# Splitting the values product of attention units over two tiles of a software pipeline

### Which function is being tuned?

```python
for e in range(E):
    q, k, v = x @ wq[e], x @ wk[e], x @ wv[e]
    scores = scale * (q @ k.transpose(0, 2, 1))
    scores = np.where(causal, -1e9, scores)
    scores = scores - scores.max(-1, keepdims=True)
    a = np.exp(scores)
    a /= a.sum(-1, keepdims=True) + 1e-09
    ye = a @ v @ wo[e]
    out += (weight of expert e for each token) * ye
...
return x + np.maximum(layer_norm(x) @ w_ch1, 0.0) @ w_ch2
```

### What was edited?

The step "values" now carries a half: the first half of the keys of unit u is multiplied in tile 2u + 2, the second in tile 2u + 3, into the same PSUM bank. ScalarE's copy goes with the second half, VectorE's reciprocals of the row sums with the first. The turning back and the weighing move from tile 2u + 3 to tile 2u + 4; that of unit 10 comes after the last tile. In the MLP's beginning, the last unit's two halves and its turning back lie behind the first, second and third up product. The norm steps begin one tile later.

```diff
-    NORM_FROM, NORM_THIN = 2 * E + 3, 4 * E
+    NORM_FROM, NORM_THIN = 2 * E + 4, 4 * E + 1
...
-        last = [("values", n // 2 - 1)] if n % 2 == 0 and n >= 2 else []
+        last = [("values", n - 2)] if n >= 2 else []
         if n >= 4 * E - 2:
             MIXTURE += last
             last = []
         if n + 2 < TILES:
             MIXTURE.append(("exp", n + 2))
         MIXTURE += norm[1] + last
-        if n % 2 == 1 and n >= 3:
-            MIXTURE.append(("back", n // 2 - 1))
+        if n % 2 == 0 and n >= 4:
+            MIXTURE.append(("back", n // 2 - 2))
+    MIXTURE.append(("back", UNITS - 2))
...
-        order = [("up", 0), ("values", UNITS - 1), ("up", 1), ("back", UNITS - 1), ("up", 2)]
+        order = [("up", 0), ("values", TILES - 2), ("up", 1), ("values", TILES - 1), ("up", 2), ("back", UNITS - 1)]
...
-                elif step == "values":
-                    u = n
+                elif step == "values" and n % 2 == 1:
+                    u = n // 2
                     act.wait_ge(s["av_done"], b * UNITS + u + 1)
...
-                elif step == "values":
-
-                    u = n
+                elif step == "values" and n % 2 == 0:
+
+                    u = n // 2
                     cols = rs[:, 2 * u:2 * u + 2]
...
                 elif step == "values":
-                    u = n
+                    u, half = n // 2, n % 2
                     e, last_j = tile_at(2 * u + 1)
-                    pe.wait_ge(s["pt_lo"], b * PTN + PT_LAST[2 * u + 1])
-                    if u > 0:
-                        pe.wait_ge(s["ot_done"], b * UNITS + u)
-                    for j in range(last_j + 1):
+                    if half == 0:
+                        pe.wait_ge(s["pt_lo"], b * PTN + PT_LAST[2 * u + 1])
+                        if u > 0:
+                            pe.wait_ge(s["ot_done"], b * UNITS + u)
+                    mid = (last_j + 1) // 2
+                    for j in range(mid) if half == 0 else range(mid, last_j + 1):
                         lo_col = P if j == last_j else 0
                         for a in (HI, LO):
                             ins = mm(psum[:, B_AV, lo_col:2 * P], vh[:, j, e, :, :].rearrange("p a d -> p (a d)"),
                                      probs_t[:, u % 2, a, j, lo_col:2 * P],
                                      start=j == 0 and a == HI, stop=j == last_j and a == LO)
-                    ins.then_inc(s["av_done"], 1)
+                    if half == 1:
+                        ins.then_inc(s["av_done"], 1)
```

### Where does the old version spend its time?

The page is one execution under the profiler, slowest core; times in us unless marked ns, Lnnn a source line. Parts: engine busy times, 40 slices in busy tenths (PEclk is TensorE's granted clock), DMA queues, the critical chain, the costliest instruction groups (busy, mean ns, idle before and its releaser), DMA issues.

```text
span 806.7 us, 17958 instructions
## 1 busy us (share of the span) xinstructions
PE 736.4 (91%) x6512; PEld 684.9 (85%) x6512; DVE 500.6 (62%) x1425; ACT 285.2 (35%) x725; POOL 112.9 (14%) x152
## 2 busy tenths in 40 slices
PE   4768898999998989999999989899999989999994
PEld 4658797999897878899989879799989988889994
DVE  4974887446764688536676478744676568844221
ACT  0123576221111576432111367622111247732110
POOL 5979450010000000000000000001000000000000
PEclk9988999999999999999999999999999999999998
DMA  9995000005353300003355400000532030000000
GB/s 141 164 291 112 2 2 2 2 20 79 61 80 63 80 1 2 1 1 60 59 81 74 107 2 2 2 2 20 79 61 41 21 79 1 2 2 1 20 21 20
DMA packets 119681, 37.48 MB, mean 46 GB/s; under 512 B 114896, under 2 KB 114912, under 8 KB 119584
## 3 DMA queue, kind: packets, MB, share of 16 engines
q1 hardware_dynamic: 112288, 24.78, 20.4%
q0 software_dynamic: 4128, 11.03, 4.4%
q10 hardware_dynamic: 3168, 0.39, 0.5%
HBM read 25.17 MB, written 4.72 MB: 37 GB/s over the span
## 4 chain that ended last, share of the span: by engine, by line
PE 70%; DVE 10%; issue 6%; POOL 5%; ACT 5%; DMA 2%; SPq 1%; DVEq 0%; ACTq 0%; POOLq 0%
PE psum L1060 19%; PE psum L1073 18%; PE psum L953 6%; PE psum L1002 4%; PE psum L956 3%; PE psum L990 3%; PE psum L1033 3%; PE psum L892 2%; PE psum L908 2%; DVE x_all L641 2%; DVE nm L759 2%; PE psum L872 2%; POOL raw L358 2%; ACT x_all L529 2%; DVE qk L641 1%
## 5 line engine op out<-in xcount | busy, mean ns | idle before, releaser
L1060 PE MATMUL psum<-qk,w 128*128 128x256 f32 x1296 | 184.4, 286 | 0.0
L1073 PE MATMUL psum<-w,qk 128*128 128x384 f32 x864 | 179.6, 344 | 0.2
L1060 PEld LDWEIGHTS psum<-qk,w 128*128 128x128 f32 x1296 | 168.5, 188 | 3.3 <-issue 1.2
L1073 PEld LDWEIGHTS psum<-w,qk 128*128 128x128 f32 x864 | 145.0, 188 | 4.0 <-issue 2.9
L820 DVE SCALAR_TENSOR_TENSOR qk<-psum,qk 128x256 fp32r<-128x256 f32 x144 | 60.9, 423 | 140.8 <-ACT qk L602 138.2
L602 ACT ACTIVATE qk<-psum 128x256 fp32r<-128x256 f32 x144 | 55.2, 384 | 248.0 <-PE psum L1060 248.0
L529 ACT ACTIVATE x_all<-psum 128x512 fp32r<-128x512 f32 (+3 forms) x152 | 65.8, 455 | 97.5 <-PE psum L920 65.5
L641 DVE TENSOR_TENSOR x_all<-psum,x_all 128x512 fp32r<-128x512 f32 (+3 forms) x152 | 75.2, 508 | 22.7 <-ACT x_all L529 20.9
L641 DVE TENSOR_TENSOR qk<-psum,qk 64x384 fp32r<-64x384 f32 (+1 forms) x88 | 48.9, 556 | 44.4 <-ACT qk L529 43.3
L564 ACT ACTIVATE fs<-psum,nm 128x640 f32<-128x640 f32 (+2 forms) x96 | 60.9, 634 | 27.0 <-DVE nm L759 26.1
L990 PE MATMUL psum<-ident,fs 128*128 128x128 f32 x336 | 55.4, 282 | 10.1 <-DVE x_all L641 5.5
(11 more groups left out here) (123 smaller groups left out, 1029.1 us busy)
## 6 DMA issues: line engine op xcount, KB each, us to landing
q_swap<-qk SPq DMA_DIRECT2D x32, 192.0 KB, 3.5
ld<-in_alpha_dram SPq DMA_DIRECT2D x24, 192.0 KB, 3.2
ld<-in_q_dram SPq DMA_DIRECT2D x24, 192.0 KB, 3.9
ld<-in_k_dram SPq DMA_DIRECT2D x24, 192.0 KB, 4.6
w_in<-in_moe_w_ch_dram POOLq DMA_DIRECT2D x6, 768.0 KB, 10.4
out_dram<-x_wide POOLq DMA_DIRECT2D x24, 192.0 KB, 2.3
ldv<-in_v_dram SPq DMA_DIRECT2D x22, 96.0 KB, 4.3
ldv<-in_v_dram SPq DMA_DIRECT2D x22, 64.0 KB, 3.6
```

What stands on the lines that cost most here:

```text
L1060: ins = mm(bank(B_UP[m % 2], MT), w1[:, wa, kt, f * P:(f + 1) * P], xnt[:, xa, kt, c0:c0 + MT], start=kt == 0 and wa == xa == HI, stop=kt ...
L1073: ins = mm(bank(B_ACC[t], DM), hid(m)[:, ha, t * P:(t + 1) * P], w2[:, wa, f, :], start=f == 0 and ha == wa == HI, stop=f == FT - 1 and wa ...
```

### What were the times without the change?

| | |
|---|---|
| time, median of 3 runs | 808.43 us (808.38 to 808.83) |
| the profiled execution | 808.5 us, span 806.7 us, mean granted TensorE clock 0.985 |
| TensorE (PE) busy | 736.4 us, 91% |
| VectorE (DVE) busy | 500.6 us, 62% |
| ScalarE (ACT) busy | 285.2 us, 35% |
| chain that ended last | PE 70%, DVE 10%, ACT 5% |
| second batch's stretch 280 to 335 us | PE 48.92, DVE 44.68, ACT 37.58 us busy of 55.00 |

### Faster or slower?

The kernel now needs 3.2% more time.

The changed kernel took 835.98 us (median of 4 runs, 833.75 to 840.18) against 808.63 us (808.38 to 809.38) before: a ratio of 1.0319, 95% interval 1.0284 to 1.0355. It is slower by 27 us. The profiled execution took 837.61 us, its span is 835.7 us, and the mean granted clock of TensorE is 0.960 where it was 0.985; in the other three executions of the changed kernel it was 0.961 to 0.971.

The account below looks back on a forecast made before the run. The prediction took the mixture stage as bound by TensorE, with short waits for VectorE's low parts. 7 us won less 5.6 us given back made it 1.4 us faster: 806.6 us, range 803.0 to 811.5.

Parts of the forecast that it names:

- Some 7 us come off TensorE's short waits: Mixture stage: product between turnings covers waits for VectorE's low parts, 4.6 of 5.5 us (turning), 2.5 of 5.6 (values product).
- The end: End of each mixture: first down product waits for the last weighing, losing 1.1 us a batch, 4.4 us over the batches.
- The turning back of the last unit but one: Late in each mixture: it loses the turning that stood between, some 0.3 us a batch, 1.2 us in all.
- The strongest rival named: Mixture gaps are VectorE's own backlog and only move, so 5.6 us stay unpaid: 813 us; chance of slower 0.25.

### Why was the prediction wrong?

The forecast was 806.6 us, 803.0 to 811.5, with faster as the likeliest; the kernel took 835.98 us against 808.63. The main cause of the measured outcome, with about half of the loss, is TensorE's clock: the rearranged norm steps leave TensorE idle for 1.4 to 1.5 us in one late tile of each batch, and in three of four batches the granted clock then falls from 1.00 to 0.50 (2.4 to 1.2 GHz), for 10 us in one and 13.7 us in two. Ten products that nothing reads, put into that one gap with the rest of the change kept, held the clock at 1.00 behind it and brought the ratio from 1.0319 to 1.0170. In the profile, the first three batches' mixtures and ends together take 13.6 us more than three times the last batch's, in which the clock held there, after the kernel before's own spread of 0.3 us is taken off. The other half is not the clock; it is lost at 1.00 too.

The 29.0 us of span add up as follows: 13.6 us where the clock fell; 4.4 us at the mixtures' ends at full clock (5.5 against 4.4 us, four times); 3.2 us in the mixtures at full clock (49.4 against 48.6 us, four times); 6.8 us in the MLP; 1.0 us in the projections.

- **"Some 7 us come off TensorE's short waits": this is the step that failed.** The forecast counted 4.6 us off the turning's waits for VectorE and 2.5 us off the values product's. Over the whole run the turning's fell by 1.5 us, from 5.5 to 4.0; the values product's rose from 5.6 to 6.5 us, and 3.1 us of waiting for ScalarE's copy came on top. A mixture at full clock became 0.8 us longer, where 1.75 us a batch had been counted as won. The forecast took the waits one by one and held each to be covered by the product that was moved in front of it, and looked at TensorE's order only. The turning back and the weighing moved from the odd to the even tile, and with them 0.59 us of VectorE came ahead of the odd tile's row maximum and low part. With the product left whole, the weighing late and the norm steps in their old places a mixture at full clock took 53.5 us, 4.9 more than before, and the kernel 840.08 us (ratio 1.0331); with the product split it took 51.5 us and the kernel 830.62 us (ratio 1.0242); with the norm steps a tile later too, which is the change, 49.4 us. So the split does win about 2 us a batch, as was thought, but against a loss of the same change. That VectorE's order is how the weighing does its harm is read from the timeline and was not tried by itself.
- **The norm steps were left out of the sum.** That they begin a tile later puts about 1.0 us of statistics at the head of an odd tile, ahead of the low part that the next values product wants. In the kernel before with only this shift TensorE idles 1.67 us there, and that kernel is slower by 0.84% (0.57 to 1.11%). The shift also costs in the MLP: 4.6 us in that run, of which 3.0 us are new waits of a down product for VectorE, and with it undone in the changed kernel the MLP is back at 426.1 us against 426.2. Of the change's 6.8 us in the MLP the other 2.2 us lie almost wholly in longer idle time ahead of the second and third batch's projections (1.98 and 2.06 us against 0.99 and 1.03 in that run); why stays open. The shift is not all loss: at full clock it took a mixture with late weighing from 51.5 to 49.4 us. With the norm steps in their old places the first turning of a finished chunk waits 0.76 us for that weighing, and the values product up to 1.41 us for ScalarE's copy; in the changed kernel the first wait is gone and the second is 0.32 us at most.
- **The lower clock was not considered.** The waits of the kernel before, 0.6 us at most inside the running mixture and 1.2 us at its start, had left it at 1.00 from the second batch on. Seven microseconds of gaps were traded as if one of 1.5 us cost what three of 0.5 cost. The Trainium skill, page "TensorE: Matmul & The Clock Gate", section "A second HAM failure mode: psum-queue depth-cycling", tells of a kernel whose small pauses between groups of matmuls let the clock swing between two levels. The trace agrees as far as it goes: 0.50 after the 1.52 us wait in three batches, 1.00 with the wait filled. The wait does not decide it alone: with the later norm steps on the kernel before, the clock fell behind the 1.67 us wait in one batch of four.
- **The end was right.** The first down product was forecast to wait 1.1 us a batch for the last weighing, 4.4 us in all; it waits 1.14 us. With the old order there, on top of the old norm steps, the ratio fell from 1.0242 to 1.0202; the intervals overlap, but in the two profiles the ends sum to 24.5 and 20.5 us. The turning back of the last unit but one was sized at 0.3 us more a batch; its wait went from 0.24 to 0.78 us in the last batch, and there it waits for the weighing before it and not for ScalarE's copy.
- **The strongest rival named was half right.** It said that VectorE's backlog only moves, so that 5.6 us stay unpaid, and gave 813 us (on top of 808.43 that makes 814). At full clock the mixture and its end bear that out, with 3.2 and 4.4 us lost; what it lacked was the clock and the MLP.

In the changed kernel the statistics moved by one slot alone, so that they stand behind that low part, cut the 1.52 us wait to 0.55 us and brought the ratio to 1.0182 (1.0144 to 1.0221). By the profile's last batch the mixture is then 49.0 us, still not under 48.6.

### What carries over to other kernels?

When steps of a software pipeline are moved, write down for every engine, not only for the one that is busiest, what now stands ahead of the operation that the next stage waits for; here half a microsecond of weighing and one of statistics on VectorE decided it. Count what moves along with the named change (here the norm steps and the order at the stage's end) as terms of their own. On TensorE do not sum waits alone: one wait of 1.5 us can be followed by 10 to 14 us at half the clock, as in three of four batches here, and then costs more than the wait.

### What did the runs show of the hardware?

- The same idle time did not always lower the clock. After waits of 1.52 us the changed kernel's clock was 0.50 in three batches; after 1.41 us in the fourth it stayed at 1.00. In the kernel before with late norm steps, the clock fell to 0.50 behind a wait of 1.67 us in the third batch and stayed at 1.00 behind the same wait in the first and second and behind 1.64 us in the last.
- The fall came at the end of the wait (first batch, 131.03) or 1.3 and 1.5 us after it (second and third), and lasted into dense work: in the second batch TensorE was busy for 13.23 of the 13.70 us from 332.40 on, at 0.50.
- VectorE takes its instructions in order: it did the statistics from 329.25 on, while the low part that TensorE waited for came at 330.56, though ScalarE's copy for it had ended at 329.13. The Trainium skill, page "TensorE: Matmul & The Clock Gate", section "Architectural detail: the array is 16× 32×32, not 1× 128×128", says that VectorE and ScalarE are strictly first in, first out; the trace agrees.
